# Loading V once per key and copying the overlapping rows on chip, with the split of W_out and of M over three engines changed

## The diff under test

Values: DRAM now holds each key's row once, 25 chunks of 32 keys per head (406 KB a round), and the 8 memory rows per chunk in an array of its own (97.5 KB a round). Four DMAs a round fill rows 0 to 31 and 56 to 63 of each head's half of `vW`. The rows 32 to 55 of a window are the first 24 of the next chunk; GpSimd copies them for the left head, ScalarE for the right head, and TensorE waits for both. The windows of `kW` have the memory rows last in place of first.

Last layer: ScalarE now rounds all 128 rows of M, and VectorE takes the remainder from that and no longer makes a rounded copy of its own. Of the eight blocks of `Wl`, VectorE still computes four; the other four are scaled by ScalarE into `Wg` and subtracted by GpSimd. The order of the first tiles on ScalarE and VectorE is changed accordingly. In the loop over tiles SyncE issues the bounce before the store.

```diff
 def load_v(g):
     wait(sp, pv_done, g - 1)
-    sp.dma_start(vW[:, g % 2].rearrange("p c d -> p (c d)"), v_dram[g]).then_inc(v_in[g % 2], 16)
+    rows = vW[:, g % 2].rearrange("p c d -> p (c d)")
+    for hh in range(2):
+        sp.dma_start(rows[hh * KEYS:hh * KEYS + CHUNK], v_dram[g, hh]).then_inc(v_in[g % 2], 16)
+    for hh in range(2):
+        sp.dma_start(rows[hh * KEYS + WIN:(hh + 1) * KEYS, 0:NC * (D + 1)], vm_dram[g, hh])\
+            .then_inc(v_in[g % 2], 16)
...
 def tile(i, p):                      # SyncE
     pp = 1 - p
+    if has(i, 1):
+        bounce(i - 1, pp)
     if has(i, 5):
         store(i - 5, pp)
-    if has(i, 1):
-        bounce(i - 1, pp)
...
+            for g in range(G + 2):   # GpSimd; the copies into kW under "if g < G" as before
...
+                if g >= 2:
+                    v = g - 2
+                    pool.wait_ge(v_in[v % 2], 64 * (v // 2 + 1))
+                    pool.wait_ge(kw_set, 2 * min(g + 1, G))
+                    wait(pool, v_left, v)
+                    pool.tensor_copy(vW[CHUNK:WIN, v % 2, 0:NC, :], vW[0:WIN - CHUNK, v % 2, 1:NC + 1, :])\
+                        .then_inc(v_left, 1)
...
-            for i in range(2, 5):
-                restage(i)
+            restage(2)
+            restage(3)
+            for c in range(4, FC2):
+                pool.wait_ge(w_scaled, c - 3)
+                pool.wait_ge(w_high, c + 1)
+                pool.wait_ge(uc_ready, 1)
+                pool.tensor_tensor(Wl[:, c, :], Wg[:, c - 4, :], Wh[:, c, :].bitcast(F32), ALU.subtract)\
+                    .then_inc(w_low_pool, 1)
+                if c == 5:
+                    restage(4)
...
                     act.activation(Z[:, it % 2], Z[:, it % 2], ACT.Exp, ...
+                if 1 <= it <= G:     # ScalarE
+                    v = it - 1
+                    act.wait_ge(v_in[v % 2], 64 * (v // 2 + 1))
+                    act.activation(vW[KEYS + CHUNK:KEYS + WIN, v % 2, 0:NC, :],
+                                   vW[KEYS:KEYS + WIN - CHUNK, v % 2, 1:NC + 1, :], ACT.Copy).then_inc(v_right, 1)
...
             prepare(0, 2)
             for n in range(2):
                 act.wait_ge(m_sum, n + 1)
-                act.activation(Mst[0:2 * NS, n * 512:(n + 1) * 512], psum[0:2 * NS, 4 + n, :], ACT.Copy)\
-                    .then_inc(m_high, 1)
+                act.activation(Mst[:, n * 512:(n + 1) * 512], psum[:, 4 + n, :], ACT.Copy).then_inc(m_high, 1)
...
             exps(0, 0)               # ScalarE, first tiles
+            exps(1, 1)
             prepare(6, FC2)
             high_of_turned(0)
-            exps(1, 1)
+            scaled(4, 6)
             squares(0, 0)
+            scaled(6, FC2)
...
-                dve.wait_ge(m_sum, n + 1)
-                dve.tensor_copy(Mtmp[2 * NS:P, cols], psum[2 * NS:P, 4 + n, :]).then_inc(dstep, 1)
-                dve.wait_ge(dstep, 7 + n)
-                dve.tensor_tensor(Mst[2 * NS:P, cols], psum[2 * NS:P, 4 + n, :], Mtmp[2 * NS:P, cols].bitcast(F32),
+                dve.wait_ge(m_high, n + 1)
+                dve.tensor_tensor(Mst[2 * NS:P, cols], psum[2 * NS:P, 4 + n, :], Mst[2 * NS:P, cols].bitcast(F32),
                                   ALU.subtract).then_inc(m_ready, 1)
...
-            w_lows(0, 2)             # VectorE, first tiles
+            w_lows(0, 1)
             maxima(0, 0)
-            w_lows(2, 5)
+            maxima(1, 1)
             weigh(0, 0)
             centre(0, 0)
-            w_lows(5, 6)
-            maxima(1, 1)
-            w_lows(6, 7)
+            w_lows(1, 2)
             low(0)
-            maxima(2, 0)
             weigh(1, 1)
             centre(1, 1)
-            w_lows(7, FC2)
+            maxima(2, 0)
+            w_lows(2, 4)
```

More of the change, by code:

```diff
@@ L22, in wait, with program @@
     engine.wait_ge(sem, count)
-def program(nc, consts, qk_dram, v_dram, w1, w2, w_in, w_out, out):
+def program(nc, consts, qk_dram, v_dram, vm_dram, w1, w2, w_in, w_out, out):
     B, H, S, D, NM = 4, 8, 768, 64, 8
@@ L48, in program @@
     assert HP == DC and KEYS == 64 and D == 64 and P == 4 * NS and DC == 4 and E == 8 and T == 6
-    assert tuple(qk_dram.shape) == (G, P, S + KW) and tuple(v_dram.shape) == (G, P, NC * (D + 1))
+    assert tuple(qk_dram.shape) == (G, P, S + KW) and tuple(v_dram.shape) == (G, 2, CHUNK, (NC + 1) * (D + 1))
     ctx = ExitStack()
@@ L93, in program @@
             ("qk", [P, 2, S + KW], F32), ("kW", [P, 2, NC, KEYS], F32),
-            ("vW", [P, 2, NC, D + 1], F32), ("Z", [P, 2, T, 2, KEYS], F32), ("PT", [P, T, P], F32),
+            ("vW", [P, 2, NC + 1, D + 1], F32), ("Z", [P, 2, T, 2, KEYS], F32), ("PT", [P, T, P], F32),
             ("x", [P, 2 * HP, T, P], F32), ("xT", [P, DC, S], F32),
@@ L120, in program @@
         (blocks, uT), _ = layout(A, [("blocks", [P, 2, F2], F32), ("uT", [P, 2, 4, F2 // 4], F32)])
+        Wg = nc.alloc_sbuf_tensor_at("Wg", [P, 4, DM], F32, offset=A + 3 * SLOT)
         turned_dram = nc.dram_tensor("turned_dram", (2, P, F2), F32).ap()
-        (Mst, Mtmp, e_sb, u_sb, junk, utH, utL, o_sb), used = layout(RING, [
-            ("Mst", [P, F2], F32R), ("Mtmp", [P, F2], F32R), ("e_sb", [P, 2, F2], F32), ("u_sb", [P, 2, F2], F32),
+        (Mst, e_sb, u_sb, junk, utH, utL, o_sb), used = layout(RING, [
+            ("Mst", [P, F2], F32R), ("e_sb", [P, 2, F2], F32), ("u_sb", [P, 2, F2], F32),
             ("junk", [P, F2], F32), ("utH", [P, 2, FC2, P], F32R), ("utL", [P, 2, FC2, P], F32R),
@@ L131, in program @@
         v_in = [sem(f"v_in{i}") for i in range(2)]
+        v_left, v_right = sem("v_left"), sem("v_right")
         consts_set, kw_set = sem("consts_set"), sem("kw_set")
@@ L158, in program @@
         m_part_dve, m_part_act, m_sum, m_high = sem("m_part_dve"), sem("m_part_act"), sem("m_sum"), sem("m_high")
-        w_high, w_low = sem("w_high"), sem("w_low")
+        w_high, w_low, w_scaled, w_low_pool = sem("w_high"), sem("w_low"), sem("w_scaled"), sem("w_low_pool")
         win_in = [sem(f"win_in{n}") for n in range(2)]
@@ L325, in _ @@
             pool.wait_ge(consts_set, 2)
[L327 to L336, removed]
+            for g in range(G + 2):
+                if g < G:
+                    pool.wait_ge(qk_in[g % 2], 16 * (g // 2 + 1))
+                    wait(pool, scored, g - 1)
+                    wait(pool, v_left, g - 2)
+                    keys = qk[:, g % 2, S:S + KW]
+                    windows = bass.AP(keys.tensor, keys.offset, [keys.ap[0], [CHUNK, NC], [1, WIN]])
+                    pool.tensor_copy(kW[:, g % 2, :, 0:WIN], windows).then_inc(kw_set, 1)
+                    pool.tensor_copy(kW[:, g % 2, :, WIN:KEYS],
+                                     qk[:, g % 2, S + KW - NM:S + KW].unsqueeze(1).to_broadcast([P, NC, NM]))\
+                        .then_inc(kw_set, 1)
+                if g >= 2:
[5 more added lines that the diff above has]
+                        .then_inc(v_left, 1)
             pool.wait_ge(kw_set, 2 * G)
+            pool.wait_ge(v_left, G)
             for n in range(4):
@@ L478, in _, with scaled @@
                 act.wait_ge(m_sum, n + 1)
-                act.activation(Mst[0:2 * NS, n * 512:(n + 1) * 512], psum[0:2 * NS, 4 + n, :], ACT.Copy)\
-                    .then_inc(m_high, 1)
+                act.activation(Mst[:, n * 512:(n + 1) * 512], psum[:, 4 + n, :], ACT.Copy).then_inc(m_high, 1)
+            def scaled(first, last):
+                for c in range(first, last):
+                    act.activation(Wg[:, c - 4, :], wraw[:, c, :], ACT.Copy, scale=g_sb[:, c:c + 1]).then_inc(w_scaled, 1)
             prepare(2, 6)
@@ L824, in wait_pv @@
                 pe.wait_ge(v_in[p], loads)
+                pe.wait_ge(v_left, g + 1)
+                pe.wait_ge(v_right, g + 1)
                 wait(pe, x_copied, g)
@@ L897, in plain_round @@
                 if 0 <= it - 2 < G:
-                    wait_pv(it - 2, it % 2, 16 * ((it - 2) // 2 + 1))
+                    wait_pv(it - 2, it % 2, 64 * ((it - 2) // 2 + 1))
                     pv(it % 2)
@@ L922, in _ @@
                             scores(0)
-                    wait_pv(it - 2, 1 - odd, k * 16 + (16 + 16 * odd))
+                    wait_pv(it - 2, 1 - odd, k * 64 + (64 + 64 * odd))
                     turn_x(odd)
@@ L1065, in first_by_low @@
                 for c in range(FC2):
-                    pe.wait_ge(w_low, c + 1)
+                    if c < 4:
+                        pe.wait_ge(w_low, c + 1)
+                    else:
+                        pe.wait_ge(w_low_pool, c - 3)
                     last = pe.matmul(psum[:, 6, :], utH[:, 0, c, :], Wl[:, c, :], start=False, stop=(c == FC2 - 1))
@@ L1134, in laid_out @@
     qk = np.concatenate([pairs(q), mem, mem, pairs(k), mem, mem], axis=2)
-    vp = np.zeros((B, H, LEFT + S + RIGHT, D + 1), np.float32)
+    vp = np.zeros((B, H, (NC + 1) * CHUNK, D + 1), np.float32)
     vp[:, :, LEFT:LEFT + S, 0:D] = v
     vp[:, :, LEFT:LEFT + S, D] = 1.0
```

(10 more changed lines are left out.)

## What the kernel has to compute

```
# attention: B=4, H=8, S=768, D=64; chunks of 32 queries
for c in range(24):
    k_ctx, v_ctx = k[c*32-16 : c*32+40], v[c*32-16 : c*32+40]     # 56 keys, cut at the ends
    a = softmax(q_c @ concat(mem_k, k_ctx).T / 8)                 # 8 memory keys + 56
    out_c = a @ concat(mem_v, v_ctx)
x = out as (3072, 512)
# soft mixture: 8 experts x 4 slots
logits = x @ phi                                                  # (3072, 32)
slots = softmax(logits, over tokens).T @ x
slot_out = relu(slots @ w1[e]) @ w2[e]
x = softmax(logits, over slots) @ slot_out
# last layer
h = x @ w_in                                                      # (3072, 1024)
u = h * softmax(h)
out = ((u - mean(u)) / sqrt(var(u) + 1e-6) * g_ln) @ w_out        # (3072, 512)
```

## Where the time went without the edit

| what | value |
|---|---|
| measured, three runs | 336.42, 341.02, 339.08 us |
| the profiled execution | 336.39 us, span 334.6 us |
| TensorE busy | 288.6 us (86%) |
| VectorE busy | 199.8 us (60%) |
| ScalarE busy | 154.7 us (46%) |
| GpSimd busy | 109.8 us (33%) |
| moved by DMA | 90.11 MB, of it 73.54 MB read from HBM |

### Its profile

One profiled execution on the slowest core, in us unless ns is written; L12 is line 12 of the kernel. 1 busy time (PEld: TensorE's weight loads), 2 busy tenths in 40 slices (PEclk: granted clock), 3 DMA queues, 4 the chain that ended last, 5 costly groups with the idle time before them and its releaser, 6 DMA issues.

```text
span 334.6 us, 10443 instructions
## 1 busy us (share of the span) xinstructions
PE 288.6 (86%) x4458; PEld 204.7 (61%) x4458; DVE 199.8 (60%) x297; ACT 154.7 (46%) x264; POOL 109.8 (33%) x179
## 2 busy tenths in 40 slices
PE   1567689969968669999886999999999999999996
PEld 1355567657655433342233888887778778777884
DVE  0454585766674358300179999985876876876100
ACT  1212354535535322130066495764765675585421
POOL 3241221322220000000010232435765756756652
PEclk9999999999999999999999999999999999999999
DMA  7977999999996999999930012475575675766741
GB/s 301 396 278 263 352 375 422 395 425 394 393 393 244 376 402 372 419 429 423 419 154 0 0 63 96 165 241 193 174 246 207 213 258 177 250 203 216 251 129 65
DMA packets 28296, 90.11 MB, mean 269 GB/s; under 512 B 3056, under 2 KB 12912, under 8 KB 26608
## 3 DMA queue, kind: packets, MB, share of 16 engines
q1 hardware_dynamic: 28272, 89.80, 71.2%
HBM read 73.54 MB, written 16.25 MB: 268 GB/s over the span
## 4 chain that ended last, share of the span: by engine, by line
PE 33%; issue 23%; POOL 21%; DMA 11%; DVE 8%; ACT 3%; SPq 1%; POOLq 0%; ACTq 0%; DVEq 0%
PE psum L1080 12%; POOL utL L352 12%; DMA qk<-in_qk_dram 6%; DMA w_in_sb<-in_w_in_dram 5%; PE psum L972 4%; POOL kW L333 3%; PE psum L799 3%; PE psum L833 2%; PE psum L870 2%; PE psum L810 2%; DVE Wl L689 2%; POOL scale L374 1%; DVE u_sb L720 1%; DVE negmax L710 1%; PE psum L818 1%
## 5 line engine op out<-in xcount | busy, mean ns | idle before, releaser
L1080 PE MATMUL psum<-Wh,utH 128*128 128x512 f32 x184 | 72.6, 394 | 1.8 <-POOL utL L352 1.2
L1080 PE MATMUL psum<-Wl,utH 128*128 128x512 f32 x184 | 71.7, 390 | 0.0
L1080 PE MATMUL psum<-Wh,utL 128*128 128x512 f32 x184 | 71.6, 389 | 0.0
L352 POOL TENSOR_TENSOR utL<-uT,utH 128x512 fp32r<-128x512 f32 x38 | 55.5, 1482 | 42.6 <-ACT utH L510 42.6
L333 POOL COPY kW<-qk 128x1344 f32<-128x1344 f32 x16 | 20.9, 1307 | 69.3 <-DMA qk<-in_qk_dram 69.3
L1080 PEld LDWEIGHTS psum<-Wh,utH 128*128 128x128 f32 x184 | 34.5, 188 | 12.0 <-issue 3.8
L1080 PEld LDWEIGHTS psum<-Wl,utH 128*128 128x128 f32 x184 | 34.5, 188 | 7.3
L1080 PEld LDWEIGHTS psum<-Wh,utL 128*128 128x128 f32 x184 | 34.6, 188 | 6.9
L720 DVE SCALAR_TENSOR_TENSOR u_sb<-psum,e_sb 128x1024 f32<-128x1024 f32 x24 | 29.3, 1219 | 13.6 <-ACT e_sb L487 12.1
L343 POOL CAST ctile<-cT 128x128 fp32r<-128x128 f32 x24 | 7.2, 309 | 81.7 <-ACT cT L465 48.7
L519 ACT ACTIVATE o_sb<-psum,scale 128x512 f32<-128x512 f32 x24 | 16.5, 687 | 37.7 <-issue 28.4
(11 more groups left out here) (122 smaller groups left out, 402.3 us busy)
## 6 DMA issues: line engine op xcount, KB each, us to landing
qk<-in_qk_dram SPq DMA_DIRECT2D x16, 784.0 KB, 6.7
vW<-in_v_dram SPq DMA_DIRECT2D x16, 780.0 KB, 6.4
ring<-in_w_dram SPq DMA_DIRECT2D x24, 512.0 KB, 7.5
slot<-in_w_dram SPq DMA_DIRECT2D x6, 2048.0 KB, 11.3
turned_dram<-blocks SPq DMA_DIRECT2D x19, 512.0 KB, 3.6
uT<-turned_dram SPq DMA_DIRECT2D x76, 128.0 KB, 2.8
ring<-in_w_dram SPq DMA_DIRECT2D x3, 2048.0 KB, 14.0
out_dram<-o_sb SPq DMA_DIRECT2D x24, 256.0 KB, 2.9
```

Source lines behind the costliest of these rows:

```text
L352: pool.tensor_tensor(utL[:, p, cs, :].rearrange("k c (q t) -> k c q t", q=4), uT[:, p].rearrange("k q (c t) -> k c q t", c=FC2)[:, cs], ut ...
L1080: last = pe.matmul(psum[:, 6 + p, :], a[:, p, c, :], w[:, c, :], start=(c == 0 and a is utH and w is Wh), stop=(c == FC2 - 1 and w is Wl))
```

## Expected

Attention was taken as bound by the one DMA queue, its gain passing through to the last layer. 7 - 1 + 1.5 + 0.5 = 8 us, plus about 1 us for shorter stalls: 339 - 9 = 330 us, range 324 to 337.

## Timing with the edit

Slower: a run takes 11.2% more time than it did.

The kernel takes 377.46 us (374.49 to 379.61, 4 runs) against 340.05 us before (336.42 to 342.32, 4 runs): a ratio of 1.112 with a 95% interval of 1.100 to 1.124. It is 37 us slower, and 330 us, range 324 to 337, was predicted.

A forecast was written before the change was run, and what follows sets the result against it.

The forecast's parts named there:

- bytes saved divided by the rate of the queue: Attention's value loads: 780 KB to 504 KB a round, 4.5 MB in all, 11 us of queue at 407 GB/s; 7 counted.
- uneven use of the engines by the 8-row transfers: Attention's value loads: named, with TensorE's little room below a round, as reason to count 7 of the 11 us.
- The copies: Attention: estimated at 1.5 us on GpSimd and 1.6 us on ScalarE, neither engine full; about 1 us of loss counted.
- values land just behind keys whose windows are needed first: Attention: given, with GpSimd and ScalarE not being full, as reason to count the copies at only about 1 us.
- the rival that I named: Attention: ScalarE and GpSimd wait in order for values ahead of needed copies; 0.5 us more a round, 346 us; slower given 0.06.
- the set-up of M: Last layer, first tiles: VectorE's remainder of M now waits for ScalarE's rounding, which gives back some 0.7 us.
- four blocks of the low part of W_out off VectorE: Last layer, first tiles, bound by VectorE: four Wl blocks at 0.69 us leave it, 2.8 us; 1.5 us gained counted.
- The bounce ahead of the store: Later in the last layer, TensorE busy 90.58 of 92 us: putting the bounce first can bring 0.5 us.

## Review

### Why the prediction was wrong

The forecast was 330 us, 9 us faster; the kernel takes 377.46 against 340.05, 37 us slower.

**The main cause: narrow loads of V land on few partitions, and the DMA engines, which bound attention, move bytes at two thirds of the rate.** With the narrow transfers in place of the wide one, and no copies in either (so that part of the sum over the values is left out), the time was 371.0 us against 344.5, 26.6 us more. Of two kernels that differ only in where the 64 rows of a round land, partitions 0 to 63 gave 374.4 us and 32 to 95 gave 354.1. Transfers by themselves ran at 421 GB/s for 128 rows, 204 for partitions 0 to 63, 417 for 32 to 95, 202 for 0 to 31 and 58 for 8 rows. A packet of 6240 B took 238 ns in the wide transfer and 455 in the one of 8 rows.

**The step that failed: bytes saved divided by the rate of the queue.** I took 4.5 MB at 407 GB/s as 11 us of queue and counted 7. The rate was not a property of the queue but of the shape that was being changed. In the window from 47 to 73 us the engines were busy all the time both before and after, but moved 407 GB/s before and 274 after. Counted by packets in the two kernels without copies, the new loads of V take about as much engine time as the old (1 us more over the whole kernel), so nothing is saved, and the loads of keys and weights beside them, whose shape and size were not changed, take 20 us more. The prediction had named uneven use of the engines by the 8-row transfers, and held it for a small deduction from a gain. The Trainium skill, SBUF — State Buffer, Door 1, lets partitions 0 to 31 and 0 to 63 reach eight of sixteen ports, and the rates of 202 and 204 against 421 GB/s agree. Why the neighbours' packets slow down is argued and not shown: engines that a narrow load holds up come to their next packet later.

**The copies were counted by their duration, and their place in the order was the cost.** The durations were right (1.51 us on GpSimd, 1.50 on ScalarE, estimated 1.5 and 1.6). But I gave them about 1 us in all, and with wide loads and both copies the kernel took 354.1 us against 344.5 without: 9.6 us, of which some 1.3 are by estimate the 0.5 MB more that this kernel loads. I had argued that values land just behind keys whose windows are needed first. The chain shows a loop instead: the product with the values frees the buffer, the next load goes out, ScalarE waits for it to copy, and the softmax weights that TensorE wants next stand behind that copy. In the changed kernel it takes 15 us for two rounds (60.12 to 75.25 us, 8.75 of them the load). This is the mechanism of the rival that I named, each round longer by waits on ScalarE and GpSimd; it has about the size given to it (0.5 us a round, 8 us in 16), but the larger loss beside it was not in that sentence. Alone the two cost 26.6 and 9.6 us, together 33.0; the 3 us between are within the spread of these runs.

**The last layer: the set-up of M was right, the gain was not.** ScalarE and VectorE now do M one behind the other, and the stretch from ScalarE's half of the partial sum to the last remainder grew from 3.79 to 4.45 us, the 0.7 us that were forecast. I counted 2.8 us gained by taking four blocks of the low part of W_out off VectorE, 1.5 us in the sum for the stretch. At first it shows: the first product starts 7.7 us after the last remainder of M (216.81 less 209.15), before it was 10.0 (182.82 less 172.79). Most of it is lost again: 40 us behind the last remainder TensorE has been busy for 37.34 us, before for 36.97, with 169 and 170 matmuls. The timeline after, VectorE and GpSimd (start, duration):

```profile
217.21 2.55 POOL L415 TENSOR_TENSOR Wl<-Wg,Wh 128x512 fp32r<-128x512 f32 x2 [6.45 <-ACT Wg L512]
217.27 1.22 DVE L753 SCALAR_TENSOR_TENSOR u_sb<-psum,e_sb 128x1024 f32<-128x1024 f32 x1
...
218.72 1.59 DVE L761 TENSOR_SCALAR u_sb<-u_sb,negmean 128x1024 f32<-128x1024 f32 x1
...
219.70 0.76 POOL L359 CAST ctile<-cT 128x128 fp32r<-128x128 f32 x1
...
220.42 2.97 POOL L415 TENSOR_TENSOR Wl<-Wg,Wh 128x512 fp32r<-128x512 f32 x2
221.36 2.58 DVE L722 SCALAR_TENSOR_TENSOR Wl<-wraw,fixed,Wh 128x512 fp32r<-128x512 f32 x2
```

While GpSimd subtracts its blocks, VectorE's pass over 1024 columns takes 1.59 us in place of 0.76, and its two blocks 2.58 us in place of twice 0.75; GpSimd's small cast takes 0.76 us in place of 0.3; the pass at 217.27, which reads PSUM, keeps its 1.22 us. The work that was moved slows the engine it was taken from. The Trainium skill, SBUF — State Buffer, Who interferes with whom, has VectorE and GpSimd share a pair of ports, locked for a whole instruction, where VectorE's instruction has two inputs in SBUF or runs in a mode that uses both ports; which passes grew here and which did not agrees with it.

From the last remainder to the end the layer takes 163.4 us, before 161.8. This net loss falls later, in the loop over the tiles. Both kernels from 60 to 80 us behind the last remainder, before and after (busy PE, PEld, DVE, ACT, POOL; clock, DMA share, GB/s):

```profile
232.79:252.79 20.00, 19.10 (x83) 15.18 (x82) 15.33 (x21) 14.62 (x27) 12.07 (x16) 1.00 0.64 223
```
```profile
269.15:289.15 20.00, 17.58 (x76) 13.77 (x75) 13.72 (x18) 13.27 (x23) 11.31 (x16) 1.00 0.62 210
```

TensorE is busy 1.5 us less in these 20 us.

**The bounce ahead of the store was given 0.5 us, and the trace shows a loss behind it.** (The bounce turns u by way of DRAM.) In 92 us of the steady part TensorE was idle 1.42 us before and 2.91 after. In the trace after, ScalarE's copies of the result into `o_sb` wait 16.2 us in 9 waits for stores that now go out behind the bounce; in the trace before none of their waits is put down to a store. ScalarE's idle time ahead of these copies grew from 37.7 to 45.9 us. One such wait, from the timeline after:

```profile
269.42 0.69 ACT L552 ACTIVATE o_sb<-psum,scale 128x512 f32<-128x512 f32 x1 [3.83 <-DMA out_dram<-o_sb]
...
271.09 1.15 ACT L543 ACTIVATE utH<-uT 128x512 fp32r<-128x512 f32 x2
...
271.80 2.97 POOL L368 TENSOR_TENSOR utL<-uT,utH 128x512 fp32r<-128x512 f32 x2 [2.57 <-ACT utH L543]
...
273.19 0.49 PE L1116 MATMUL psum<-Wh,utH 128*128 128x512 f32 x1 [1.23 <-POOL utL L368]
```

ScalarE rounds `utH` only behind `o_sb`, GpSimd's remainder waits for it, and TensorE for that, 1.23 us. That the order of bounce and store is the cause is read from the trace; no run undoes it alone. With V's loads and copies undone and all else kept, the kernel took 344.5 us, a ratio of 1.018 (1.001 to 1.034) to the one before, so the changes beside V gained nothing and probably cost a little; its last layer shows the same loss as the full change. How it divides between the split of W_out and M, the bounce and the keys' order was not tried.

**What stays open.** TensorE's clock was granted at 0.92 in the mean over the profiled run, before at 1.00; that was one of the fastest runs of the kernel before, and others of it were granted 0.945 to 0.995. In the stretch from 88 to 96 us after the change it was 0.57, near the 1.2 GHz level, and the 24 matmuls at 90.67 us took 3.63 us there against 1.93 us for as many at 57 us, at the full 2.4 GHz. TensorE had stood 1.40 us waiting for the softmax weights just before, but with wide loads and no copies the same 24 took 3.63 us once as well, at 77 us. TensorE's busy time grew by 15.8 us for the same matmuls. So a part of the loss is passed on by the clock; that it follows from the longer waits is likely and not shown, as no run holds the clock and the waits apart.

### What to carry to other kernels

Where a full DMA queue is the bound, cost a transfer by the partitions that it lands on before counting its bytes: 504 KB in four loads of 32 and 8 partitions took 2.9 us where 780 KB over 128 partitions took 1.9, and in the kernel the loads beside them slowed down. If 64 rows are enough, try them at partitions 32 to 95, which ran like all 128; fewer rows across partition 64 were not tried. And price a copy on an in-order engine by what stands behind its wait, and work moved between VectorE and GpSimd by what both take while they run together.

### What the runs showed of the hardware

- 64 rows to partitions 0 to 63: 204 GB/s, and 32 rows to 0 to 31: 202 GB/s; the same 64 rows to 32 to 95: 417 GB/s; all 128: 421 GB/s; four transfers of a quarter of the columns each: 378 GB/s.
- 8 rows at a time: 58 GB/s, at a DMA share of 0.54. The Trainium skill, DMA: Bandwidth & Descriptors, Why a DMA increments its semaphore by 16 and not by 1, spreads a transfer over the largest number of engines up to 16 that divides its rows, eight here; a share near half agrees.
- A DMA share of 1.00 does not mean that the engines move what they can: it was 1.00 at 274 GB/s and 1.01 at 407.
- VectorE's pass over 1024 columns took 1.59 us beside GpSimd's subtraction and 0.76 us without it; a pass that reads PSUM kept its 1.22 us beside it.
